# Block sums of v: from the loaded tiles on TensorE instead of from a second, turned copy of v

### What is the reference?

```python
k_sum = k.reshape(B, H, nb, block, D).max(axis=3)
v_sum = v.reshape(B, H, nb, block, D).mean(axis=3)      # nb = 24 blocks of 32
scores_l = masked where |pos - pos'| >= 16, of scale * q @ k.T
scores_s = scale * q @ k_sum.T + log(block)
a = softmax(concat(scores_l, scores_s))
out = a @ concat(v, v_sum)
x = soft_moe(out)          # 8 experts, 4 slots each
x = switch_moe(x)          # one expert of 8 for each token
```

### What does the change do?

The load of `vt` and the halvings go. TensorE forms the sums of a pair from the 12 loaded tiles of v, with one matmul for each tile against a 96 x 32 selector of ones and zeros (`of_block`, a sliding slice), tile t into the quarter t % 4 of the output's partitions. So four partial sums lie on partitions 0, 32, 64 and 96. VectorE copies all of them; GpSimd moves three to the partitions of the fourth, adds the four in two additions, and spreads the result as before. The constants `sel4` are built earlier, ahead of the first pair.

```diff
-        vb = [small[:, 1416 + SLAB * u:1416 + SLAB * (u + 1)] for u in range(2)]
+        vparts = small[:, 840:840 + 4 * VW].rearrange("p (j c) -> p j c", j=4)
+        vpart = vparts[:, 3, :]
+        of_block = small[0:WK, 1608:1608 + NB - 2 + SLAB]
...
-        block_sums = [av[u][3 * SLAB:4 * SLAB, BANK - P:BANK] for u in range(2)]
+        tile_sums = [av[u][:, BANK - VW:BANK] for u in range(2)]
...
 # SyncE, for every pair
                     load_qk(b, pair)
-                    load_vT(b, pair)
                     load_v(b, pair)
...
 # GpSimd
             def fill_sums(n):
                 b, pair = n // NPAIR, n % NPAIR
-                pool.wait_ge(vsum_ready, n + 1)
-                pool.wait_ge(v_loaded[pair], b * 16 + 16)
+                pool.wait_ge(vpart_ready, n + 1)
+                for j in range(3):
+                    link(pool.tensor_copy(vparts[WK:KC, j, :], vparts[j * SLAB:j * SLAB + NB, 3, :]))
+                link(pool.tensor_tensor(vparts[WK:KC, 0:2, :], vparts[WK:KC, 0:2, :], vparts[WK:KC, 2:4, :], ALU.add))
+                link(pool.tensor_tensor(vsum[WK:KC, :], vparts[WK:KC, 0, :], vparts[WK:KC, 1, :], ALU.add))
                 if b:
                     pool.wait_ge(av_done, (n - NPAIR + 1) * NG)
                 sums = vsum[WK:KC, :].unsqueeze(1).broadcast_to([NB, NT, VW])
...
-            def halve(n):
-                pool.wait_ge(vT_loaded[n % 2], n // 2 * 16 + 16)
-                if n >= 2:
-                    pool.wait_ge(vsum_done, n - 1)
-                t = vT[n % 2]
-                for w in (16 * NB, 8 * NB, 4 * NB, 2 * NB):
-                    link(pool.tensor_tensor(t[:, 0:w], t[:, 0:w], t[:, w:2 * w], ALU.add))
-                pool.tensor_tensor(vb[n % 2][:, 0:NB], t[:, 0:NB], t[:, NB:2 * NB], ALU.add).then_inc(vb_ready, 1)
-                pool.wait_ge(vb_ready, n)
+            link(pool.memset(of_block, 0.0))
+            own = of_block[:, NB - 2:NB]
+            link(pool.memset(own, 1.0))
+            link(pool.affine_select(out=own, in_=own, compare_op=ALU.is_ge, fill=0.0, base=-WINDOW,
+                                    pattern=[[-BLOCK, 2]], channel_multiplier=1))
+            link(pool.affine_select(out=own, in_=own, compare_op=ALU.is_ge, fill=0.0, base=WINDOW + BLOCK - 1,
+                                    pattern=[[BLOCK, 2]], channel_multiplier=-1))
+            for b in range(1, B):
+                last = pool.tensor_tensor(sel4[:, 0, :], sel4[:, 0, :] if b > 1 else ident[:, 0:SLOTS],
+                                          ident[:, b * SLOTS:(b + 1) * SLOTS], ALU.add)
...
+            last.then_inc(selectors_ready, 1)
+            pool.wait_ge(selectors_ready, 1)
             fill_gaps(0)
-            halve(1)
             fill_sums(0)
             for n in range(1, B * NPAIR):
                 fill_gaps(n)
                 fill_sums(n)
-                if n + 1 < B * NPAIR:
-                    halve(n + 1)
...
 # TensorE
-            def sums_by_block(b, pair, u):
-                if isinstance(b, int) and b * NPAIR + pair == 0:
-                    pe.wait_ge(first_vb, 1)
-                else:
-                    pe.wait_ge(vb_ready, b * NPAIR + pair)
-                pe.matmul(block_sums[u], vb[pair % 2], ident[:, :], start=True, stop=True, tile_position=(0, 3 * SLAB),
-                          skip_group_check=True).then_inc(vsum_done, 1)
+            def sums_by_tile(b, pair, u):
+                pe.wait_ge(v_loaded[pair], b * 16 + 16)
+                for t in range(NT):
+                    j = t % NPAIR
+                    last = pe.matmul(tile_sums[u][j * SLAB:(j + 1) * SLAB, :],
+                                     of_block[:, NB - 2 - 2 * t:NB - 2 - 2 * t + SLAB], v_win[pair][0:WK, t, :],
+                                     start=t < NPAIR, stop=t >= NT - NPAIR, tile_position=(0, j * SLAB),
+                                     skip_group_check=True)
+                last.then_inc(vpart_done, 1)
...
             scores(0, 0)
-            sums_by_block(0, 0, 0)
+            pe.wait_ge(selectors_ready, 1)
+            sums_by_tile(0, 0, 0)
...
 # ScalarE, at the start
-            for n in range(2):
-                act.dma_start(vT[n], vt[0, n]).then_inc(vT_loaded[n], 16)
...
 # VectorE (halve_first, its part for pair 0, is gone too)
-            def copy_block_sums(b, pair, u):
-                dve.wait_ge(vsum_done, b * NPAIR + pair + 1)
-                dve.tensor_copy(vsum[3 * SLAB:4 * SLAB, 1:1 + P], block_sums[u]).then_inc(vsum_ready, 1)
+            def copy_tile_sums(b, pair, u):
+                dve.wait_ge(vpart_done, b * NPAIR + pair + 1)
+                dve.tensor_copy(vpart, tile_sums[u]).then_inc(vpart_ready, 1)
```

More of the change, by code:

```diff
@@ L18, with attention_soft_moe_switch_moe @@
 K_STRIDE = 120
-def attention_soft_moe_switch_moe(nc, shape, qk, v, vt, phi, w1, w2, emb, tau, w1b, w2b, out):
+def attention_soft_moe_switch_moe(nc, shape, qk, v, phi, w1, w2, emb, tau, w1b, w2b, out):
     B, H, S, D = shape
@@ L97, in attention_soft_moe_switch_moe @@
             v_win.append(carve(NT * VW).rearrange("p (t d) -> p t d", t=NT))
-        vT = [carve(S), comb[:, :, :].rearrange("p q s -> p (q s)")]
         qT = [t[:, 0:S] for t in qkT]
@@ L216, in sums_of @@
             return av[u][:, 0:2 * (HALF + 1 + D)].rearrange("p (h c) -> p h c", h=2)[:, :, 0:D + 2:D + 1]
-        consts_ready = sem("consts_ready"); pool_seq = sem("pool_seq")
+        consts_ready = sem("consts_ready"); selectors_ready = sem("selectors_ready"); pool_seq = sem("pool_seq")
         dve_seq = sem("dve_seq"); act_seq = sem("act_seq")
@@ L221, in attention_soft_moe_switch_moe @@
         v_loaded = [sem(f"v_loaded{u}") for u in range(NPAIR)]
-        vT_loaded = [sem(f"vT_loaded{u}") for u in range(2)]; vb_ready = sem("vb_ready"); first_vb = sem("first_vb")
-        vsum_done = sem("vsum_done"); vsum_ready = sem("vsum_ready"); sums_filled = sem("sums_filled")
+        vpart_done = sem("vpart_done"); vpart_ready = sem("vpart_ready")
+        sums_filled = sem("sums_filled")
         kmax_ready = sem("kmax_ready"); gaps_filled = sem("gaps_filled"); pair_started = sem("pair_started"); top_seq = sem("top_seq")
@@ L336, in load_qk @@
                 sp.dma_start(qkT[pair], qk[b, pair]).then_inc(qk_loaded[pair], 16)
-            def load_vT(b, pair):
-                n = b * NPAIR + pair
-                if n >= 2:
-                    if n > 2:
-                        sp.wait_ge(vb_ready, n - 2)
-                    else:
-                        sp.wait_ge(first_vb, 1)
-                    sp.dma_start(vT[n % 2], vt[b, pair]).then_inc(vT_loaded[n % 2], 16)
             def load_v(b, pair):
@@ L430, in _ @@
             pool.memset(mask[:, :, :], 0.0)
-            pool.memset(band, 0.0)
-            pool.memset(vb[0], 0.0)
-            link(pool.memset(vb[1], 0.0))
+            link(pool.memset(band, 0.0))
             for u in range(2):
-                pool.memset(probsT[u][3 * SLAB:4 * SLAB, :, :], 1.0e-9)
-            link(pool.memset(vsum[3 * SLAB:4 * SLAB, :], float(BLOCK)))
+                last = pool.memset(probsT[u][3 * SLAB:4 * SLAB, :, :], 1.0e-9)
+            link(last)
             link(pool.memset(ident[:, :], 0.0))
@@ L470, in fill_gaps @@
                 pool.wait_ge(gaps_filled, n + 1)
-            def halve(n):
-                pool.wait_ge(vT_loaded[n % 2], n // 2 * 16 + 16)
-                if n >= 2:
-                    pool.wait_ge(vsum_done, n - 1)
-                t = vT[n % 2]
-                for w in (16 * NB, 8 * NB, 4 * NB, 2 * NB):
-                    link(pool.tensor_tensor(t[:, 0:w], t[:, 0:w], t[:, w:2 * w], ALU.add))
-                pool.tensor_tensor(vb[n % 2][:, 0:NB], t[:, 0:NB], t[:, NB:2 * NB], ALU.add).then_inc(vb_ready, 1)
-                pool.wait_ge(vb_ready, n)
+            link(pool.memset(of_block, 0.0))
[8 more added lines that the diff above has]
+                                          ident[:, b * SLOTS:(b + 1) * SLOTS], ALU.add)
+                if b + 1 < B:
+                    link(last)
+            last.then_inc(selectors_ready, 1)
+            pool.wait_ge(selectors_ready, 1)
             fill_gaps(0)
-            halve(1)
             fill_sums(0)
@@ L488, in _ @@
                 fill_sums(n)
-                if n + 1 < B * NPAIR:
-                    halve(n + 1)
-            for b in range(1, B):
-                link(pool.tensor_tensor(sel4[:, 0, :], sel4[:, 0, :] if b > 1 else ident[:, 0:SLOTS],
-                                        ident[:, b * SLOTS:(b + 1) * SLOTS], ALU.add))
             pool.memset(ones[:, :], 1.0)
@@ L600, in weighted_values @@
                 if g == 0:
-                    ahead_pair(sums_by_block, b, pair + 1, u)
+                    ahead_pair(sums_by_tile, b, pair + 1, u)
                 for h in range(2):
@@ L1068, in attended @@
                 if g == 0:
-                    ahead_pair(copy_block_sums, b, pair + 1, u)
```

(7 more changed lines are left out.)

### What did one profiled run look like?

The page is one execution under the profiler, slowest core; times in us unless marked ns, Lnnn a source line. Parts: engine busy times, 40 slices in busy tenths (PEclk is TensorE's granted clock), DMA queues, the critical chain, the costliest instruction groups (busy, mean ns, idle before and its releaser), DMA issues.

```text
span 393.9 us, 9237 instructions
## 1 busy us (share of the span) xinstructions
PE 329.4 (84%) x3258; PEld 236.1 (60%) x3259; DVE 175.8 (45%) x403; ACT 144.1 (37%) x329; POOL 100.8 (26%) x181
## 2 busy tenths in 40 slices
PE   1989877978798998969858358999999999999980
PEld 1667655656566763332215116788888888888870
DVE  2587856758587551272112849323322323312321
ACT  1476746556577432230100044331331332331320
POOL 5676564563676000000000000201101101101100
PEclk9999989889999998996988586999999999999995
DMA  8999999999967906899960460011011011011010
GB/s 312 358 418 412 419 415 421 400 412 416 418 245 258 382 4 214 275 400 400 398 237 0 175 257 1 27 53 53 27 53 53 32 47 53 27 53 53 27 53 28
DMA packets 23752, 81.61 MB, mean 207 GB/s; under 512 B 2216, under 2 KB 2216, under 8 KB 21680
## 3 DMA queue, kind: packets, MB, share of 16 engines
q1 hardware_dynamic: 20832, 74.13, 48.4%
q0 software_dynamic: 1920, 6.29, 4.2%
q10 hardware_dynamic: 976, 0.87, 0.6%
HBM read 74.99 MB, written 6.29 MB: 206 GB/s over the span
## 4 chain that ended last, share of the span: by engine, by line
PE 60%; DMA 17%; DVE 9%; POOL 4%; ACT 4%; issue 3%; SPq 1%; ACTq 0%; DVEq 0%; POOLq 0%
PE ps L846 34%; DMA ring<-in_vt 10%; DMA ring<-in_moe_w 5%; PE ps L832 3%; PE ps L606 3%; PE ps L751 3%; PE ps L619 3%; PE ps L576 2%; DMA comb<-in_vt 2%; POOL ring L479 2%; ACT work L878 2%; PE ps L714 2%; PE ps L674 2%; DVE ps L1039 1%; PE ps L627 1%
## 5 line engine op out<-in xcount | busy, mean ns | idle before, releaser
L846 PE MATMUL ps<-high_w2b,hid_high 128*128 x192 | 76.1, 396 | 2.9 <-DVE hid_low L1280 2.9
L846 PE MATMUL ps<-low_w2b,hid_high 128*128 x192 | 75.6, 394 | 0.0
L846 PE MATMUL ps<-high_w2b,hid_low 128*128 x192 | 75.4, 393 | 0.0
L878 ACT ACTIVATE work<-ps,small 128x120 f32<-128x120 f32 x192 | 53.7, 365 | 47.4 <-DVE small L1043 47.1
L532 POOL DMA_INDIRECT out_x<-work,small x24 | 23.5, 980 | 149.6 <-DVE small L1273 58.7
L1280 DVE SCALAR_TENSOR_TENSOR hid_low<-ps,hid_high 128x1024 fp32r<-128x1024 f32 x26 | 31.8, 1225 | 58.4 <-ACT hid_high L973 58.4
L955 ACT ACTIVATE work<-ps,small 128x512 f32<-128x512 f32 x24 | 16.5, 689 | 97.4 <-PE ps L846 94.5
L846 PEld LDWEIGHTS ps<-high_w2b,hid_high 128*128 128x128 f32 x192 | 36.6, 191 | 10.8 <-issue 3.5
L576 PE MATMUL ps<-ident,work 128*120 128x128 f32 x192 | 33.5, 300 | 9.8 <-ACT work L878 9.7
L846 PEld LDWEIGHTS ps<-high_w2b,hid_low 128*128 128x128 f32 x192 | 36.5, 190 | 7.8
L846 PEld LDWEIGHTS ps<-low_w2b,hid_high 128*128 128x128 f32 x192 | 36.7, 191 | 7.1
(11 more groups left out here) (214 smaller groups left out, 355.1 us busy)
## 6 DMA issues: line engine op xcount, KB each, us to landing
ring<-in_moe_w SPq DMA_DIRECT2D x15, 2048.0 KB, 14.4
ring<-in_qk SPq DMA_DIRECT2D x16, 1104.0 KB, 16.1
ring<-in_v SPq DMA_DIRECT2D x16, 780.0 KB, 13.6
ring<-in_vt SPq DMA_DIRECT2D x7, 384.0 KB, 12.7
comb<-in_vt SPq DMA_DIRECT2D x7, 384.0 KB, 12.0
x_or_g<-in_moe_w SPq DMA_DIRECT2D x1, 2048.0 KB, 9.0
ring<-in_moe_w SPq DMA_DIRECT2D x4, 512.0 KB, 5.6
whole_w2b<-in_moe_w SPq DMA_DIRECT2D x4, 512.0 KB, 9.1
```

Of the source, the lines that this page charges most:

```text
L846: last = pe.matmul(ps[:, 4 + u, :], hidden_part[:, u, m * P:(m + 1) * P], matrix[:, bass.ds(e * UNIT + m * DM, DM)], start=m == 0 and i == ...
L878: last = act.activation(probs[u][:, j, :], sc[u][:, j // 2, (j % 2) * KC:(j % 2 + 1) * KC], ACT.Exp, bias=negmax[u][:, j:j + 1], scale=flo ...
```

### How long did it take before?

| what | before |
|---|---|
| median of 3 runs | 397.46 us (395.41 to 397.49) |
| the profiled execution: its time, its span | 395.63 us, 393.9 us |
| TensorE matmuls busy | 329.4 us, 84% |
| VectorE, ScalarE, GpSimd busy | 175.8, 144.1, 100.8 us |
| bytes moved, mean rate | 81.61 MB, 207 GB/s |
| rate in 20 to 40 us and in 40 to 80 us | 414 and 415 GB/s |
| loads of vt: each, count | 384.0 KB, 16 |
| loads of qk and of v: each, count | 1104.0 and 780.0 KB, 16 and 16 |
| matmul of the sums for the second pair, and for the last | starts at 15.48 us, and near 119.7 us |
| granted TensorE clock over the execution | 0.933 |

### What did the forecast say?

The prediction took TensorE to bound the kernel where the change acts: 397.5 us less 7.5 us of waits plus 6 us of matmuls gives 396.0 us, between 391.0 and 401.5 us.

### What happened to the run time?

Change in run time: -1.2%.

| | before | changed |
|---|---|---|
| median | 396.45 us (395.41 to 397.49, 4 runs) | 391.87 us (390.79 to 392.20, 4 runs) |
| ratio, 95% interval | | 0.988 (0.984 to 0.992) |
| the profiled execution: time, span | 395.63, 393.9 us | 391.78, 389.7 us |
| bytes moved | 81.61 MB | 75.32 MB |
| granted TensorE clock | 0.933 | 0.947 |

The changed kernel is faster by 4.6 us, 1.2%. The forecast was a gain of 1.5 us, and the measured time lies 0.9 us above the lower end of its range. In the profiled executions attention gives way to the turning of x (the long run of transposes in the chain of waits) at 132.64 us before and at 128.50 us after, 4.1 us earlier; the spans differ by 4.2 us. So the gain is made in attention and is there at the end.

The account below looks back on a forecast made before the run.

Parts of the forecast that it names:

- The main cause, that the second load kept the queue over-full: In attention, the turned load of v, 6.3 MB of a queue full for most of the first 110 us, is removed.
- What the waits cost: In attention, TensorE's four waits for GpSimd's halved sums go, 7.5 us in all.
- That TensorE without its rests would be granted less clock: On TensorE, lower clock longer: 3 us plus 10 us of matmuls less 7.5 us give 403 us; slower by over 0.5%: 0.31.
- What the matmuls cost: On TensorE, 12 matmuls replace one per pair: 0.33 to 0.62 us more, taken as 0.37 us, 6 us in all.
- That qk and v would not wait: In attention's queue, a pair's 1.93 MB need 4.6 us at 415 GB/s, less than a pair's work.
- That GpSimd's small copies, additions and fill take about 3.5 us: On GpSimd, small copies and the fill need about 3.5 us and have a pair's length.
- the start hardly moves: At the kernel's start, one load less to wait for, more constants to build; hardly any shift.
- That the end of attention carries to the end of the kernel: After attention, weight loads start by its end, so they move along; no separate size given.

### Why was the prediction right, and where its sizes were off?

The forecast was 396.0 us, a gain of 1.5 us: 7.5 us of waits removed, 6 us of matmuls added. It measured 391.9 us, a gain of 4.6 us, near the lower end of the range of 391.0 to 401.5 us. The direction and the two terms were right. The first was too small by 3.5 us and the second by 0.9 us, so the second miss hides a part of the first: in the profiled executions 11.0 us were removed by the end of attention and 6.9 us added, 4.1 us net.

**The main cause, that the second load kept the queue over-full: right.** Attention's loads and four early weight loads of 2 MB for the first expert layer filled the queue at some 415 GB/s. TensorE waited four times, 7.5 us in all, for the block sums that GpSimd formed from the turned second copy of v, which had landed late. With that load alone left out of the kernel before, it took 384.6 us; with all loads kept and only the four weight loads moved behind attention's, 384.8 us; with the load put back into the changed kernel, unread, 396.7 us, as the kernel before. So the change is faster because the load is gone from the queue. GpSimd's halvings were no part of it: in the first of these runs they were all still done.

**What the waits cost, taken as 7.5 us: too small; it is 11.0 us.** This is the step that failed: the prediction took off the total of TensorE's waits and nothing for what follows a wait. Before, 13 pairs took 96.8 us; without the load 85.9 us. Of the 3.5 us beyond the waits 3.3 are TensorE's clock: behind three of the four waits it fell to 1.2 GHz for about 3.4 us (granted clock 0.50 to 0.52 there), and a pair took 7.7 us in place of 6.63. The trace of the kernel before held this: a stretch from 67.19 to 81.10 us at 0.88 of the clock began exactly where a wait ended. It was read as two pairs of 6.95 us each; it was one pair of 7.72 us, with its 3.4 us at half clock, and the next one cut off 2.7 us before its end at 83.77 us, with a wait of 2.14 us still to come.

**That TensorE without its rests would be granted less clock: wrong, the other way round.** This was the strongest way that the prediction saw to a slower kernel, 403 us, which even lay outside its own range. With the rests gone the clock stayed at 1.00 from the second pair's sums to the last's, and its mean over the execution rose from 0.933 to 0.947. It is the rest that costs clock here: with the load or the early weights out of the way of the kernel before, the waits and the low clock were both gone (1.00 in attention's pairs), and with the load put back into the changed kernel the clock fell again behind a wait of 1.68 us (0.79 over the pair). The Trainium skill, "TensorE: Matmul & The Clock Gate", section "HAM oscillation — how this bites in real kernels", tells of a kernel whose bursts of matmuls start at the lower clock because a wait for a load, some 3 to 5 us long, stands ahead of each. This trace agrees that waits cost clock, but here waits of 1.6 to 2.1 us did it, three times in four, and in two of the three the clock fell only 1.0 and 1.6 us after the wait had ended.

**What the matmuls cost, taken as 0.37 us for a pair and 6 us in all: right for a pair, 0.9 us short in all.** A pair without waits went from 6.63 to 6.97 us, 0.34 us more. The profile's records of these matmuls, two for each, take 33 ns each (0.80 us for 24), between the 26 and the 40 ns from which they were estimated. That they fell between was partly luck: the 26 ns of records with 120 columns were scaled to 130 columns, but the 40 ns were taken as they stood, from records with 65 columns, and scaled likewise would have given 1.92 us for the sums of a pair. With 4 of the 12 matmuls a pair took 0.44 us less, so the sums stand on TensorE's path at nearly full length. In all the changed kernel gave back 6.9 us: 4.4 us in the 13 pairs from the third pair's sums to the last pair's, 0.5 us before them, 1.1 us in pairs that took longer than 6.97 or 6.76 us, and 0.9 us from the last pair's sums to the turning of x. At 0.34 us for each of 16 pairs the sums are 5.5 us of it, by estimate; what delays the kernel by the other 1.4 us was not tried.

**That qk and v would not wait: right.** In the changed kernel the queue still moves 416 GB/s, and from 16 us to the end of attention TensorE waits for no load. The margin was thin: with 0.39 MB a pair more in the queue, the load put back, v was late by 3.5 us in all.

**That GpSimd's small copies, additions and fill take about 3.5 us, and that the start hardly moves: right.** From its first small copy to the end of the fill GpSimd takes 3.8 us, and a pair has 6.97; the sums for the second pair start at 15.85 us, 15.48 before.

**That the end of attention carries to the end of the kernel: right here, but not exact.** 4.1 us there became 4.2 us of the span, with 3.5 us in between, at the last expert layer's longest group of matmuls. With the load put back, attention ended 5.1 us later than in the changed kernel and the kernel only 2.9 us later.

What the argument missed is that the gain did not need the change, which trades 11.0 us of late loads for 6.9 us, most of it matmuls. Moving the four weight loads behind the last v gets the 11 us at no cost that the runs show, 384.8 us, and then the change is a loss: with the weights late in both, the changed kernel took 393.9 us. In the profiled execution of that run 3.6 us come from a pause of TensorE at the end of attention that the changed kernel has only in small; without them it is still a loss.

### What carries over to other kernels?

When a queue is full, ask first what else is in it that is not needed yet. Here the weights for the first expert layer were issued from 30.1 us on; issued from 96.7 us on, they were worth as much as a load taken out, and needed no work in its place. Price a wait of TensorE at its length plus the stretch behind it, by comparing whole periods with and without a wait, not by adding up the rows of waits. A stretch at a reduced mean clock that begins where a wait ended, as the one of 0.88 did here, may be a part of that wait's price and no steady state: look at it pair by pair.

### What did the runs show of the hardware that was not expected?

- TensorE's clock fell after short rests. Behind idle times of 1.73, 1.63 and 2.14 us it was at 1.2 GHz for some 3.4 us, behind one of 2.04 us not at all. It fell at once behind the first (granted clock 0.52 from 51.13 us), but later behind the other two: after the wait that ended at 67.19 us the matmuls took their usual time up to 68.14 us, and after the one that ended at 83.77 us up to 85.33 us. From there on the transposes took 1.11 us (0.65 us at full clock). A pause of 1.28 us in another run was followed by a granted clock of 0.50 as well; what decides whether and when it falls is open.
- Twelve matmuls over four quarters of the array's columns cost the chain 0.80 us, and one matmul alone 0.34 us. In the changed kernel's listing of this line (count; shortest, median and longest record in ns; first and last start), a record lasts 273 ns or more, and yet the chain has 24 of them in 0.80 us, one every 33 ns:

```profile
L572 PE MATMUL ps<-ring,small x48: 273/274/299, 66.1 to 73.6; 96*32 96x130 f32 x48
```

- The first three pairs of the changed kernel from its second pair's sums on take 7.47, 7.38 and 7.39 us in place of 6.97, at full clock; in the last two TensorE waits for no data but the exponentials. In one of them VectorE starts its copy of the sums 2.06 us behind the start of the sums, 0.43 us later than in a pair of 6.97 us, and the chain of waits calls 0.48 us there "issue", time for which the profile shows no cause. What delays it is open; it was not tried.
